# Mish of the first layer: from exp, log and six VectorE steps to one ScalarE table function

## Chip, cores and metric

The kernel runs on one core of one Trainium2 chip. The metric is device time in microseconds, the median of several executions. The engines are named as in the profile: PE is TensorE's matmul (PEld its weight load), DVE is VectorE, ACT is ScalarE, POOL is GpSimd, SP is SyncE, which here only issues DMAs.

## The reference

Three stages follow one another; x is 2304 tokens of 512.

```python
# attention over 4 x 8 heads of 576 tokens, blocks of 64, then
h = x @ w_in                                   # 512 -> 2048
sp = np.where(h > 20.0, h, np.log1p(np.exp(np.minimum(h, 20.0))))
g = h * np.tanh(sp)                            # mish
x2 = g @ w_out                                 # 2048 -> 512
# then an RMS norm and a gated layer: silu(xn @ w_gate) * (xn @ w_val) @ w_out2
```

The change is in the middle stage, the "first layer".

## The kernel before, in words

All matrices are kept as a high and a low part (fp32r), and each product is made of three passes (high x high, high x low, low x high). Attention ends at about 207 us, the first layer at about 600 us, and the gated layer follows.

The first layer walks over 6 chunks of 384 tokens. A chunk has 8 steps (`J1`), each for a pair of 128-wide tiles of the 2048 hidden columns; a step is numbered s = 8 * chunk + j, 48 steps in all. On PE, step s holds an up pair (L1405: 24 matmuls into two PSUM banks, 0 and 1 for even j, 2 and 3 for odd j) and then the down pair of step s - 2 (L1424: 24 matmuls into banks 4 to 7). So two steps of elementwise work can be in flight. Chunk 0 has its first up pair inside the end of attention and no down pair in its first two steps. Chunk 5 (`last`) also prepares the gated layer: after steps 40 and 44 two small matmuls (`mean_round`, L1434) give a mean of squares, which DVE reads (`mean_square`, L1035, semaphore `ms_eps`), ACT turns into a guess of the reciprocal root (`guess_rms`, Ln and Exp), and DVE sharpens, scales x2 (L1054) and splits it (`block_low`, L1067, semaphore `op_low`).

In a step before the change ACT takes exp of the two banks (`exp_h`, L693), DVE makes a numerator n in two instructions (L1003, L1005), ACT makes a reciprocal of n + 2 as Ln and Exp (`inverse`, L699, L701), DVE sharpens it in three instructions and multiplies by h, which it reads from the banks (L1015, L1018, L1021, L1025; semaphore `g_done`). Then comes the split of g: ACT copies it as the high part (`g_high`, L686, `gH_done`), DVE subtracts for the low part (`g_low`, L1029, `gL_done`). In both engines' orders, written out by hand, the split of step s - 1 stands inside step s.

The waits that matter are these. An up pair waits for `g_done` of the pair that had its banks two steps earlier. A down pair waits for `gL_done` of its own step. `g_high` of step s waits for `down_done` of step s - 2, because it writes the `gHL` buffer that this down pair reads. The first down pair of a chunk waits for `x2_out`, the evacuation of the chunk before (`evacuate_x2`, L707), which ACT does ahead of its work of j = 2. In chunk 5, the up tiles f = 3 and f = 11 (second of their pairs in steps 41 and 45) wait for `ms_eps`, because `mean_round` used bank 3.

After step 47's up pair, PE's order is: down pair 45, down pair 46, two products of the gated layer (`plain_product(0, f, 0)`, L1460, waiting for `op_low` 1), down pair 47, then the rest of the gated layer. The weights of that layer come by `load_wop` (SP), which waits for DVE's split of the weights two before (`weight_low1`, `weight_low2`); POOL adds them up on arrival (`weight_sums`, L563 to L568).

Chunks 1 to 4 are the body of a hardware loop of two turns on PE, ACT and DVE, two chunks per turn:

```python
with pe.Fori(0, CHUNKS // 2 - 1) as i:
    chunk1(2 * i + 1, 1)
    chunk1(2 * i + 2, 0)
```

Of the kernel before, what the change touches and what calls it, by code (L numbers as in the profile page):

```python
# [14 lines left out]
ALU = mybir.AluOpType  # L15
ACT = mybir.ActivationFunctionType
# [5 lines left out]
P = 128  # L22
# [9 lines left out]
N = 384  # L32
CHUNKS = TOKENS // N
# [6 lines left out]
WIDTH = [P * (t + 1) for t in range(4)] + [S]  # L40
STAT = (0, 2, 4, 6, 8)
MASKED = -float(2 ** 30)
EXP_MAX = 485165195.4


W_EARLY = 14
# [1 line left out]
J1 = F1 // 2  # L48
# [10 lines left out]
def need(eng, sem, value):  # L59

    if value > 0 if isinstance(value, int) else True:
        eng.wait_ge(sem, value)
# [17 lines left out]
def build(nc, q, k, v, w_in, w_out, w_gate, w_val, w_out2, rms_g, out):  # L80
# [8 lines left out]
    with ctx:  # L89
        def sb(name, shape, dt=F32, at=ctx):  # L90
            return at.enter_context(nc.sbuf_tensor(name, shape, dt))

        def sem(name):
            return ctx.enter_context(nc.semaphore(name))
# [78 lines left out]

        mlp1 = ExitStack()
        gHL = [sb(f"gHL{i}", [P, 2, 2, N], F32R, at=mlp1) for i in range(2)]
        elementwise = [sb(f"elementwise{i}", [P, 2 * N], at=mlp1) for i in range(5)]
        sb("apart", [P, 640], at=mlp1)
        x2sb = sb("x2sb", [P, DT, N], at=mlp1)
        mlp1.close()
        eb, ab, sharp = elementwise[0:2], elementwise[2:4], elementwise[4]  # L180
        sb("mlp_room", [P, 8 * N + 10 * N + 640 + DT * N])


# [13 lines left out]
        ps = ctx.enter_context(nc.psum_tensor("ps", [P, 8, 512], F32))  # L197
# [46 lines left out]
        xL_done = sem("xL_done")  # L244
        up_done = sem("up_done")
        down_done = sem("down_done")
        e_done = sem("e_done")
        d_done = sem("d_done")
        n_done = sem("n_done")
        ln_done = sem("ln_done")  # L250
        r_done = sem("r_done")
        sharpened = sem("sharpened")
        g_done = sem("g_done")
        gH_done = sem("gH_done")
        gL_done = sem("gL_done")
# [322 lines left out]
        def _(act):  # L578
# [38 lines left out]
            def x_high(c, par):  # L617

                act.wait_ge(xraw_in, 32 * c + 32)

                need(act, up_done, F1 * c - F1)
                act.activation(xHL[par][:, 0], xraw[:], ACT.Copy).then_inc(xH_done, 1)
# [59 lines left out]
            def g_high(s, j):  # L682
                act.wait_ge(g_done, s + 1)

                need(act, down_done, 2 * (s - 1))
                act.activation(gHL[j % 2][:, :, 0], ab[j % 2][:].rearrange("p (f n) -> p f n", f=2), ACT.Copy)\  # L686
                    .then_inc(gH_done, 1)

            def exp_h(s, j):
                act.wait_ge(up_done, 2 * s + 2)  # L690

                need(act, sharpened, 3 * s - 3)
                act.activation(eb[j % 2][:].rearrange("p (f n) -> p f n", f=2), ps[:, 2 * (j % 2):2 * (j % 2) + 2, 0:N],  # L693
                               ACT.Exp).then_inc(e_done, 1)

            def inverse(s, j):

                act.wait_ge(n_done, s + 1)
                act.activation(eb[j % 2][:], ab[j % 2][:], ACT.Ln, bias=2.0).then_inc(ln_done, 1)  # L699
                act.wait_ge(ln_done, s + 1)  # L700
                act.activation(eb[j % 2][:], eb[j % 2][:], ACT.Exp, scale=-1.0).then_inc(r_done, 1)  # L701

            def evacuate_x2(c):
                act.wait_ge(down_done, F1 * c + F1)

                act.wait_ge(x2_stored, 16 * c + 1)
                act.activation(x2sb[:], ps[:, 4:8, 0:N], ACT.Copy).then_inc(x2_out, 1)  # L707

            def chunk1(c, par, first=False, last=False):
                for j in range(J1):  # L710
                    s = J1 * c + j
                    if j == 2 and not first:
                        evacuate_x2(c - 1)
                    exp_h(s, j)
                    if last and j == 5:
                        block_high(0)
                    if j >= 1 or not first:
                        g_high(s - 1, j - 1)
                    if j == 3 and not last:
                        x_high(c + 1, 1 - par)  # L720
                    inverse(s, j)
                    if last and j in (0, 4):
                        guess_rms(j // 4)
                    if last and j == 5:
                        weight_high1(0)
                        weight_high2(0)


            chunk1(0, 0, first=True)
            with act.Fori(0, CHUNKS // 2 - 1) as i:  # L730
                chunk1(2 * i + 1, 1)
                chunk1(2 * i + 2, 0)
            chunk1(CHUNKS - 1, 1, last=True)
            LAST = CHUNKS * J1
            g_high(LAST - 1, J1 - 1)
            block_high(1)
            weight_high1(1)
            weight_high2(1)
# [147 lines left out]
        def _(dve):  # L886
# [107 lines left out]
                    probT_out(g, 1, pT2[:, 0], ring(g, PT2A), 0)  # L994
                    probT_out(g, 1, pT2[:, 1], ring(g, PT2B), 1)

            def mish_numerator(s, j):

                e, n = eb[j % 2][:], ab[j % 2][:]
                dve.wait_ge(e_done, s + 1)  # L1000

                need(dve, gL_done, s - 1)
                dve.tensor_scalar(n, e, EXP_MAX, 2.0, ALU.min, ALU.add).then_inc(d_done, 1)  # L1003
                dve.wait_ge(d_done, s + 1)
                dve.scalar_tensor_tensor(out=n, in0=e, scalar=EXP_MAX, in1=n, op0=ALU.min, op1=ALU.mult)\  # L1005
                    .then_inc(n_done, 1)

            def mish(s, j):

                n, r = ab[j % 2][:], eb[j % 2][:]  # L1010
                dve.wait_ge(r_done, s + 1)
                dve.wait_ge(n_done, s + 1)

                need(dve, sharpened, 3 * s)
                dve.scalar_tensor_tensor(out=sharp[:], in0=n, scalar=2.0, in1=r, op0=ALU.add, op1=ALU.mult)\  # L1015
                    .then_inc(sharpened, 1)
                dve.wait_ge(sharpened, 3 * s + 1)
                dve.scalar_tensor_tensor(out=sharp[:], in0=sharp[:], scalar=2.0, in1=r, op0=ALU.subtract, op1=ALU.mult)\  # L1018
                    .then_inc(sharpened, 1)
                dve.wait_ge(sharpened, 3 * s + 2)  # L1020
                dve.scalar_tensor_tensor(out=n, in0=sharp[:], scalar=-1.0, in1=n, op0=ALU.mult, op1=ALU.mult)\  # L1021
                    .then_inc(sharpened, 1)
                dve.wait_ge(sharpened, 3 * s + 3)
                g = n.rearrange("p (f n) -> p f n", f=2)
                dve.tensor_tensor(g, ps[:, 2 * (j % 2):2 * (j % 2) + 2, 0:N], g, ALU.mult).then_inc(g_done, 1)  # L1025

            def g_low(s, j):
                dve.wait_ge(gH_done, s + 1)
                dve.tensor_tensor(gHL[j % 2][:, :, 1], ab[j % 2][:].rearrange("p (f n) -> p f n", f=2),  # L1029
                                  gHL[j % 2][:, :, 0].bitcast(F32), ALU.subtract).then_inc(gL_done, 1)  # L1030

            def mean_square(c, bank):
# [54 lines left out]
            def chunk1(c, par, first=False, last=False):  # L1087
                for j in range(J1):
                    s = J1 * c + j
                    mish_numerator(s, j)  # L1090
                    if j >= 1 or not first:
                        g_low(s - 1, j - 1)
                    if j == 4 and not last:
                        x_low(c + 1, 1 - par)
                    if last:
                        if j == 0:
                            mean_square(0, 3)
                        if j == 1:
                            sharpen_rms(0)
                        if j in (2, 3):  # L1100
                            scale_x2(0, range(2 * j - 4, 2 * j - 2))
                        if j == 4:
                            mean_square(1, 3)
                        if j == 5:
                            sharpen_rms(1)
                        if j in (6, 7):
                            scale_x2(1, range(2 * j - 12, 2 * j - 10))
                        if j == 6:
                            weight_low1(0)
                            weight_low2(0)  # L1110
                        if j == 7:
                            block_low(0)
                    mish(s, j)

            dve.wait_ge(gvec_in, 16)
            chunk1(0, 0, first=True)
            with dve.Fori(0, CHUNKS // 2 - 1) as i:
                chunk1(2 * i + 1, 1)
                chunk1(2 * i + 2, 0)
            chunk1(CHUNKS - 1, 1, last=True)  # L1120
            LAST = CHUNKS * J1
            g_low(LAST - 1, J1 - 1)
            block_low(1)
            weight_low1(1)
            weight_low2(1)
# [188 lines left out]
        def _(pe):  # L1314
# [270 lines left out]
            for g in range(PAIRS + 1):  # L1585
                cur, last, more = g < PAIRS, g >= 1, g + 1 < PAIRS
                n = 8 * (g - 1)
# [59 lines left out]
                    probT(g, 2, 1, ring(g, PT2B), 0).then_inc(pT_ps, 1)  # L1647

            chunk1(0, 0, first=True)
            with pe.Fori(0, CHUNKS // 2 - 1) as i:  # L1650
                chunk1(2 * i + 1, 1)
                chunk1(2 * i + 2, 0)
            chunk1(CHUNKS - 1, 1, last=True)
# [38 lines left out]
```

## Time and profile before

| | us |
|---|---|
| median of 3 runs | 995.21 (994.45 to 995.66) |
| the profiled execution's own time | 995.41 |
| its span, first to last instruction | 993.5 |
| PE busy | 967.1 (97%) |
| DVE busy | 777.4 (78%) |
| ACT busy | 505.2 (51%) |
| POOL busy | 258.5 (26%) |

The busy shares are means over three stages with different limits. The time outside the span, 1.9 us, belongs to start and end. PE is busy nearly everywhere, so a change of the elementwise work can only move the time at the places where PE waits for it.

### The profile page before, as it was taken

The page shows a single profiled execution, that of the slowest core. Times are in us where ns is not written, and L with a number is a line of the kernel's source. Part 1 is how long each engine was busy: PE and PEld are TensorE (multiplying, and loading weights), DVE is VectorE, ACT ScalarE, POOL GpSimd, SP SyncE. Part 2 cuts the span into 40 slices and gives each one's busy share as a digit, 9 for nine tenths or more (in the row PEclk, how much of TensorE's full clock was granted, in tenths as well). Part 3 has the DMA queues.
Part 4 walks back from the last instruction along what each step waited for, and adds up shares of the span by engine and source line. Part 5 has one row for each costly group of instructions (what it writes and reads, how often), then busy time and mean ns, then how long its engine had stood idle before and what let it go on. Part 6 is the DMA issues. An engine that isn't in the chain of part 4 may idle for free.

```text
span 993.5 us, 17279 instructions
## 1 busy us (share of the span) xinstructions
PE 967.1 (97%) x6536; PEld 887.1 (89%) x6536; DVE 777.4 (78%) x1092; ACT 505.2 (51%) x867; POOL 258.5 (26%) x243
## 2 busy tenths in 40 slices
PE   7999999989999999999999999999999999999997
PEld 5777666679999999999999989998899998999986
DVE  6888888878778788788899997877868778676443
ACT  4555554524453444534444546656566665665432
POOL 4455457310000000000055015562025640156100
PEclk9999999989999999999999999999999999999999
DMA  7666765321001010010101105332153321332122
GB/s 183 154 167 160 196 168 160 94 66 33 1 33 33 33 32 1 32 32 25 50 19 39 36 22 181 100 92 66 42 191 96 108 63 54 104 99 85 32 64 64
DMA packets 136376, 79.71 MB, mean 80 GB/s; under 512 B 64240, under 2 KB 123760, under 8 KB 136304
## 3 DMA queue, kind: packets, MB, share of 16 engines
q1 hardware_dynamic: 134960, 78.18, 27.3%
q8 instruction: 47, 0.77, 0.3%
q10 hardware_dynamic: 1344, 0.56, 0.2%
q14 instruction: 25, 0.20, 0.1%
HBM read 64.49 MB, written 14.22 MB: 79 GB/s over the span
## 4 chain that ended last, share of the span: by engine, by line
PE 78%; DVE 14%; issue 3%; ACT 3%; DMA 1%; POOL 0%; ACTq 0%; DVEq 0%; SPq 0%; POOLq 0%
PE ps L1460 18%; PE ps L1405 14%; PE ps L1424 14%; PE ps L1565 14%; PE ps L1368 4%; PE ps L1375 4%; PE ps L1362 3%; PE ps L1350 2%; DVE elementwise L1018 1%; DVE wHL L1078 1%; DVE elementwise L1015 1%; DVE elementwise L1021 1%; DVE elementwise L1005 1%; PE ps L1382 1%; ACT wHL L668 1%
## 5 line engine op out<-in xcount | busy, mean ns | idle before, releaser
L1405 PE MATMUL ps<-xHL,w_in_slots 128*128 128x384 f32 x1152 | 198.1, 329 | 6.3 <-DVE elementwise L1025 6.3
L1405 PEld LDWEIGHTS ps<-xHL,w_in_slots 128*128 128x128 f32 x1152 | 190.7, 191 | 6.9 <-issue 4.4
L1424 PE MATMUL ps<-gHL,w_early 128*128 128x384 f32 x1008 | 172.4, 328 | 2.3 <-DVE gHL L1029 2.3
L1424 PEld LDWEIGHTS ps<-gHL,w_early 128*128 128x128 f32 x1008 | 166.5, 191 | 2.6 <-DVE gHL L1029 2.6
L1460 PE MATMUL ps<-xt,wHL 128*128 128x384 f32 x816 | 144.2, 326 | 0.0
L1565 PE MATMUL ps<-wo,uHL 128*128 128x512 f32 x648 | 140.8, 379 | 0.0
L1565 PEld LDWEIGHTS ps<-wo,uHL 128*128 128x128 f32 x648 | 122.3, 189 | 17.1
L1460 PEld LDWEIGHTS ps<-xt,wHL 128*128 128x128 f32 x816 | 134.4, 189 | 0.0
L1460 PE MATMUL ps<-xb,wHL 128*128 128x384 f32 x708 | 129.5, 328 | 3.1 <-DVE col L1191 2.8
L1460 PEld LDWEIGHTS ps<-xb,wHL 128*128 128x128 f32 x708 | 116.6, 189 | 6.8 <-DVE col L1191 5.7
L693 ACT ACTIVATE elementwise<-ps 128x768 f32<-128x768 f32 x48 | 38.9, 811 | 150.7 <-PE ps L1405 131.4
L592 ACT ACTIVATE prob<-ps,negmax 128x512 f32<-128x512 f32 (+3 forms) x128 | 66.1, 525 | 79.7 <-DVE negmax L912 79.7
L563 POOL TENSOR_TENSOR wop<-wop 128x256 f32<-128x256 f32 x34 | 32.1, 944 | 245.7 <-DMA wop<-in_moe_w_val 168.3
L541 POOL TENSOR_TENSOR ssq<-xr 128x384 f32<-128x384 f32 x2 | 3.1, 1573 | 306.5 <-DMA xr<-x_scratch 285.1
L941 DVE COPY pT<-ps 128x512 f32<-128x512 f32 (+3 forms) x128 | 67.3, 568 | 18.4 <-PE ps L1368 15.5
L1015 DVE SCALAR_TENSOR_TENSOR elementwise<-elementwise 128x768 f32<-128x768 f32 x48 | 47.7, 993 | 37.0 <-ACT elementwise L701 36.9
L806 ACT ACTIVATE uHL<-u 128x768 fp32r<-128x768 f32 x36 | 30.3, 841 | 65.1 <-PE ps L1565 65.1
L699 ACT ACTIVATE elementwise<-elementwise 128x768 f32<-128x768 f32 x48 | 40.5, 843 | 35.8 <-DVE elementwise L1005 35.8
L1231 DVE TENSOR_TENSOR uHL<-u,uHL 128x768 fp32r<-128x768 f32 x36 | 34.4, 956 | 30.4 <-ACT uHL L806 30.3
L1375 PEld LDWEIGHTS ps<-pT,raw_v 128*64 128x64 f32 x640 | 34.0, 136 | 24.3 <-DVE pT L941 22.9
L686 ACT ACTIVATE gHL<-elementwise 128x768 fp32r<-128x768 f32 x48 | 40.3, 841 | 29.4 <-DVE elementwise L1025 28.3
L912 DVE TENSOR_REDUCE negmax<-ps 128x2 f32<-128x1024 f32 (+1 forms) x64 | 50.9, 818 | 5.0 <-PE ps L1362 4.0
(144 smaller groups left out, 1569.0 us busy)
## 6 DMA issues: line engine op xcount, KB each, us to landing
wop<-in_moe_w_gate SPq DMA_DIRECT2D x36, 256.0 KB, 3.4
wop<-in_moe_w_val SPq DMA_DIRECT2D x36, 256.0 KB, 3.3
wo_raw<-in_moe_w_out SPq DMA_DIRECT2D x36, 256.0 KB, 3.5
xraw<-x_scratch SPq DMA_DIRECT2D x12, 384.0 KB, 4.3
x_scratch<-x2sb SPq DMA_DIRECT2D x6, 768.0 KB, 3.2
xr<-x_scratch SPq DMA_DIRECT2D x6, 768.0 KB, 6.8
out_x<-osb SPq DMA_DIRECT2D x17, 256.0 KB, 3.7
raw_q<-in_q SPq DMA_DIRECT2D x32, 128.0 KB, 3.1
```

The lines of the kernel that those rows point to most:

```text
L592: e = act.activation(prob[t][:, p], ps[:, 2 * (i % 2) + p, c0:c0 + WIDTH[t]], ACT.Exp, bias=negmax[:, st:st + 1], accum_out=rowsum[:, st:s ...
L686: act.activation(gHL[j % 2][:, :, 0], ab[j % 2][:].rearrange("p (f n) -> p f n", f=2), ACT.Copy)\
L699: act.activation(eb[j % 2][:], ab[j % 2][:], ACT.Ln, bias=2.0).then_inc(ln_done, 1)
L912: m = dve.tensor_reduce(negmax[:, STAT[t]:STAT[t] + 2], ps[:, b:b + 2, c0:c0 + WIDTH[t]], AX_X, ALU.max, negate=True)
L941: dve.tensor_copy(dst, src).then_inc(pT_out, 1)
L1015: dve.scalar_tensor_tensor(out=sharp[:], in0=n, scalar=2.0, in1=r, op0=ALU.add, op1=ALU.mult)\
L1368: tr = pe.transpose(ps[:, bank, at + P * j:at + P * j + P], prob[t][:, p, P * j:P * j + P], ident[:])
L1375: mm = pe.matmul(ps[64 * p:64 * p + 64, PVB, P * t:P * t + P], raw_v[g % 2][:, j, p, :], rhs, start=j == 0, stop=j == t, skip_group_check= ...
L1405: mm = pe.matmul(ps[:, f % 4, 0:N], w[:, b, t], alternate(xHL[par][:, a, t]), start=n == 0, stop=n == 11, skip_group_check=True)
L1424: mm = pe.matmul(ps[:, 4 + t, 0:N], slot_of(f)[:, b, t * P:(t + 1) * P], alternate(gHL[f // 2 % 2][:, f % 2, a]), start=f == 0 and n == 0, ...
L1460: mm = pe.matmul(ps[:, bank, 0:N], wHL[n % 2][:, k, b, i * P:(i + 1) * P], alternate(x[:, a, i]), start=start and i == 0 and m == 0, stop= ...
L1565: mm = pe.matmul(ps[:, OUT_BANK[i]], uHL[t % 2][:, a, i * P:(i + 1) * P], alternate(wo[t % 3][:, b]), start=f == 0 and m == 0, stop=f == F ...
```

## The change

Mish becomes one ScalarE activation that reads the two banks and writes a tile `g_raw`; six DVE and three ACT instructions of a step go, with their semaphores, and one ACT instruction comes. The split of g moves from the next step into the step itself, on both engines. The three hardware loops become Python loops, so that chunks 1 to 4 are written out as instructions. `g_raw` has its own place in memory, given by a larger `apart`.

```diff
--- before.py
+++ after.py
@@ -40,7 +40,6 @@
 WIDTH = [P * (t + 1) for t in range(4)] + [S]
 STAT = (0, 2, 4, 6, 8)
 MASKED = -float(2 ** 30)
-EXP_MAX = 485165195.4
 
 
 W_EARLY = 14
@@ -173,11 +172,10 @@
 
         mlp1 = ExitStack()
         gHL = [sb(f"gHL{i}", [P, 2, 2, N], F32R, at=mlp1) for i in range(2)]
-        elementwise = [sb(f"elementwise{i}", [P, 2 * N], at=mlp1) for i in range(5)]
-        sb("apart", [P, 640], at=mlp1)
+        sb("apart", [P, 6 * N + 640], at=mlp1)
+        g_raw = [sb(f"g_raw{i}", [P, 2, N], at=mlp1) for i in range(2)]
         x2sb = sb("x2sb", [P, DT, N], at=mlp1)
         mlp1.close()
-        eb, ab, sharp = elementwise[0:2], elementwise[2:4], elementwise[4]
         sb("mlp_room", [P, 8 * N + 10 * N + 640 + DT * N])
 
 
@@ -244,12 +242,6 @@
         xL_done = sem("xL_done")
         up_done = sem("up_done")
         down_done = sem("down_done")
-        e_done = sem("e_done")
-        d_done = sem("d_done")
-        n_done = sem("n_done")
-        ln_done = sem("ln_done")
-        r_done = sem("r_done")
-        sharpened = sem("sharpened")
         g_done = sem("g_done")
         gH_done = sem("gH_done")
         gL_done = sem("gL_done")
@@ -683,22 +675,14 @@
                 act.wait_ge(g_done, s + 1)
 
                 need(act, down_done, 2 * (s - 1))
-                act.activation(gHL[j % 2][:, :, 0], ab[j % 2][:].rearrange("p (f n) -> p f n", f=2), ACT.Copy)\
+                act.activation(gHL[j % 2][:, :, 0], g_raw[j % 2][:], ACT.Copy)\
                     .then_inc(gH_done, 1)
 
-            def exp_h(s, j):
+            def mish(s, j):
                 act.wait_ge(up_done, 2 * s + 2)
 
-                need(act, sharpened, 3 * s - 3)
-                act.activation(eb[j % 2][:].rearrange("p (f n) -> p f n", f=2), ps[:, 2 * (j % 2):2 * (j % 2) + 2, 0:N],
-                               ACT.Exp).then_inc(e_done, 1)
-
-            def inverse(s, j):
-
-                act.wait_ge(n_done, s + 1)
-                act.activation(eb[j % 2][:], ab[j % 2][:], ACT.Ln, bias=2.0).then_inc(ln_done, 1)
-                act.wait_ge(ln_done, s + 1)
-                act.activation(eb[j % 2][:], eb[j % 2][:], ACT.Exp, scale=-1.0).then_inc(r_done, 1)
+                need(act, gL_done, s - 1)
+                act.activation(g_raw[j % 2][:], ps[:, 2 * (j % 2):2 * (j % 2) + 2, 0:N], ACT.Mish).then_inc(g_done, 1)
 
             def evacuate_x2(c):
                 act.wait_ge(down_done, F1 * c + F1)
@@ -711,14 +695,12 @@
                     s = J1 * c + j
                     if j == 2 and not first:
                         evacuate_x2(c - 1)
-                    exp_h(s, j)
+                    mish(s, j)
                     if last and j == 5:
                         block_high(0)
-                    if j >= 1 or not first:
-                        g_high(s - 1, j - 1)
+                    g_high(s, j)
                     if j == 3 and not last:
                         x_high(c + 1, 1 - par)
-                    inverse(s, j)
                     if last and j in (0, 4):
                         guess_rms(j // 4)
                     if last and j == 5:
@@ -727,12 +709,11 @@
 
 
             chunk1(0, 0, first=True)
-            with act.Fori(0, CHUNKS // 2 - 1) as i:
+            for i in range(CHUNKS // 2 - 1):
                 chunk1(2 * i + 1, 1)
                 chunk1(2 * i + 2, 0)
             chunk1(CHUNKS - 1, 1, last=True)
             LAST = CHUNKS * J1
-            g_high(LAST - 1, J1 - 1)
             block_high(1)
             weight_high1(1)
             weight_high2(1)
@@ -994,39 +975,9 @@
                     probT_out(g, 1, pT2[:, 0], ring(g, PT2A), 0)
                     probT_out(g, 1, pT2[:, 1], ring(g, PT2B), 1)
 
-            def mish_numerator(s, j):
-
-                e, n = eb[j % 2][:], ab[j % 2][:]
-                dve.wait_ge(e_done, s + 1)
-
-                need(dve, gL_done, s - 1)
-                dve.tensor_scalar(n, e, EXP_MAX, 2.0, ALU.min, ALU.add).then_inc(d_done, 1)
-                dve.wait_ge(d_done, s + 1)
-                dve.scalar_tensor_tensor(out=n, in0=e, scalar=EXP_MAX, in1=n, op0=ALU.min, op1=ALU.mult)\
-                    .then_inc(n_done, 1)
-
-            def mish(s, j):
-
-                n, r = ab[j % 2][:], eb[j % 2][:]
-                dve.wait_ge(r_done, s + 1)
-                dve.wait_ge(n_done, s + 1)
-
-                need(dve, sharpened, 3 * s)
-                dve.scalar_tensor_tensor(out=sharp[:], in0=n, scalar=2.0, in1=r, op0=ALU.add, op1=ALU.mult)\
-                    .then_inc(sharpened, 1)
-                dve.wait_ge(sharpened, 3 * s + 1)
-                dve.scalar_tensor_tensor(out=sharp[:], in0=sharp[:], scalar=2.0, in1=r, op0=ALU.subtract, op1=ALU.mult)\
-                    .then_inc(sharpened, 1)
-                dve.wait_ge(sharpened, 3 * s + 2)
-                dve.scalar_tensor_tensor(out=n, in0=sharp[:], scalar=-1.0, in1=n, op0=ALU.mult, op1=ALU.mult)\
-                    .then_inc(sharpened, 1)
-                dve.wait_ge(sharpened, 3 * s + 3)
-                g = n.rearrange("p (f n) -> p f n", f=2)
-                dve.tensor_tensor(g, ps[:, 2 * (j % 2):2 * (j % 2) + 2, 0:N], g, ALU.mult).then_inc(g_done, 1)
-
             def g_low(s, j):
                 dve.wait_ge(gH_done, s + 1)
-                dve.tensor_tensor(gHL[j % 2][:, :, 1], ab[j % 2][:].rearrange("p (f n) -> p f n", f=2),
+                dve.tensor_tensor(gHL[j % 2][:, :, 1], g_raw[j % 2][:],
                                   gHL[j % 2][:, :, 0].bitcast(F32), ALU.subtract).then_inc(gL_done, 1)
 
             def mean_square(c, bank):
@@ -1087,9 +1038,7 @@
             def chunk1(c, par, first=False, last=False):
                 for j in range(J1):
                     s = J1 * c + j
-                    mish_numerator(s, j)
-                    if j >= 1 or not first:
-                        g_low(s - 1, j - 1)
+                    g_low(s, j)
                     if j == 4 and not last:
                         x_low(c + 1, 1 - par)
                     if last:
@@ -1110,16 +1059,14 @@
                             weight_low2(0)
                         if j == 7:
                             block_low(0)
-                    mish(s, j)
 
             dve.wait_ge(gvec_in, 16)
             chunk1(0, 0, first=True)
-            with dve.Fori(0, CHUNKS // 2 - 1) as i:
+            for i in range(CHUNKS // 2 - 1):
                 chunk1(2 * i + 1, 1)
                 chunk1(2 * i + 2, 0)
             chunk1(CHUNKS - 1, 1, last=True)
             LAST = CHUNKS * J1
-            g_low(LAST - 1, J1 - 1)
             block_low(1)
             weight_low1(1)
             weight_low2(1)
@@ -1647,7 +1594,7 @@
                     probT(g, 2, 1, ring(g, PT2B), 0).then_inc(pT_ps, 1)
 
             chunk1(0, 0, first=True)
-            with pe.Fori(0, CHUNKS // 2 - 1) as i:
+            for i in range(CHUNKS // 2 - 1):
                 chunk1(2 * i + 1, 1)
                 chunk1(2 * i + 2, 0)
             chunk1(CHUNKS - 1, 1, last=True)
```

## Rows read from the trace of the kernel before

**Rows 1.** The page: the span, and the chain that ended last by engine.
```profile
span 993.5 us, 17279 instructions
...
PE 78%; DVE 14%; issue 3%; ACT 3%; DMA 1%; POOL 0%; ACTq 0%; DVEq 0%; SPq 0%; POOLq 0%
```
**Rows 2.** Windows of chunks 0 to 4: stretch, length, busy by engine, clock, DMA.
```profile
277.00:402.00 125.00, 125.00 (x771) 125.00 (x770) 102.72 (x115) 57.56 (x69) 0.00 (x0) 1.00 0.08 26
402.00:527.00 125.00, 125.00 (x771) 125.00 (x770) 106.06 (x115) 58.57 (x71) 13.46 (x9) 1.00 0.08 32
```
**Rows 3.** Timeline of PE at the layer's start: start, length, work, [idle before].
```profile
207.36 4.17 PE L1405 MATMUL ps<-xHL,w_in_slots 128*128 128x384 f32 x24
215.63 6.57 PE L1405 MATMUL ps<-xHL,w_in_slots 128*128 128x384 f32 x24 [4.11 <-DVE elementwise L1025]
222.04 4.06 PE L1424 MATMUL ps<-gHL,w_early 128*128 128x384 f32 x24
```
**Rows 4.** Timeline of PE in chunk 5 and at the layer's end.
```profile
522.34 0.52 PE L1434 MATMUL ps<-ssqHL,mean_w 128*128 128x384 f32 x2
...
542.19 4.06 PE L1424 MATMUL ps<-gHL,w_early 128*128 128x384 f32 x24
548.41 4.17 PE L1405 MATMUL ps<-xHL,w_in_slots 128*128 128x384 f32 x24 [2.15 <-DVE elementwise L1025]
...
576.16 4.06 PE L1424 MATMUL ps<-gHL,w_early 128*128 128x384 f32 x24
582.50 5.77 PE L1424 MATMUL ps<-gHL,w_early 128*128 128x384 f32 x24 [2.27 <-DVE gHL L1029]
588.11 4.06 PE L1460 MATMUL ps<-xb,wHL 128*128 128x384 f32 x24
592.01 4.06 PE L1424 MATMUL ps<-gHL,w_late 128*128 128x384 f32 x24
```
**Rows 5.** Windows after two of PE's gaps; the granted clock is third from the end.
```profile
215.60:219.00 3.40, 3.37 (x11) 3.40 (x12) 2.45 (x4) 2.46 (x3) 0.00 (x0) 0.50 0.67 221
...
582.50:585.50 3.00, 3.00 (x9) 3.00 (x10) 3.00 (x3) 0.30 (x1) 1.53 (x2) 0.50 0.00 0
```
**Rows 6.** Groups of ACT by line: busy, mean ns of one, idle before and releasers.
```profile
L686 ACT ACTIVATE gHL<-elementwise 128x768 fp32r<-128x768 f32 x48 | 40.3, 841 | 29.4 <-DVE elementwise L1025 28.3 <-PE ps L1424 1.0
L693 ACT ACTIVATE elementwise<-ps 128x768 f32<-128x768 f32 x48 | 38.9, 811 | 150.7 <-PE ps L1405 131.4 <-DVE elementwise L1021 18.2 <-DVE elementwise L1015 1.0
...
L707 ACT ACTIVATE x2sb<-ps 128x1536 f32<-128x1536 f32 x6 | 8.6, 1440 | 0.7 <-PE ps L1424 0.7
...
L796 ACT ACT_TABLE_LOAD x1 | 1.3, 1283 | 0.0
```
**Rows 7.** Timeline of ACT where the first layer begins.
```profile
206.74 0.81 ACT L693 ACTIVATE elementwise<-ps 128x768 f32<-128x768 f32 x1 [8.12 <-PE ps L1405]
```
**Rows 8.** Timeline of DVE in chunk 5.
```profile
523.26 0.55 DVE L1035 TENSOR_SCALAR ms<-ps 128x384 f32<-128x384 f32 x1
...
550.60 1.15 DVE L1054 SCALAR_TENSOR_TENSOR xr<-xr,gvec,rms 128x384 f32<-128x384 f32 x2
...
564.16 0.95 DVE L1029 TENSOR_TENSOR gHL<-elementwise,gHL 128x768 fp32r<-128x768 f32 x1
...
574.64 0.69 DVE L1084 TENSOR_TENSOR wHL<-wop,wHL 128x512 fp32r<-128x512 f32 x1
...
580.97 1.48 DVE L1029 TENSOR_TENSOR gHL<-elementwise,gHL 128x768 fp32r<-128x768 f32 x1
582.37 2.08 DVE L1054 SCALAR_TENSOR_TENSOR xr<-xr,gvec,rms 128x384 f32<-128x384 f32 x2
584.37 1.75 DVE L1067 TENSOR_TENSOR xb<-xr,xb 128x1536 fp32r<-128x1536 f32 x1
```
**Rows 9.** Timeline of POOL: the first weight sums of the gated layer.
```profile
579.38 0.85 POOL L563 TENSOR_TENSOR wop<-wop 128x256 f32<-128x256 f32 x1 [33.82 <-DMA wop<-in_moe_w_gate]
...
583.00 1.04 POOL L568 TENSOR_TENSOR wop<-wop 128x256 f32<-128x256 f32 x1
```
## Prediction

> **What bounds the kernel now.** I read the page first: nearly four fifths of the chain that ended last is PE, and DVE has 14% [rows 1]. That share of DVE is no price: a chain that is followed back can run through an engine that kept pace with PE. So the next view was busy time by stretch. In chunks 0 to 4 PE is busy in every microsecond (125.00 of 125.00, twice), with DVE at 103 to 106 and ACT at 58 [rows 2]. The reader should see that the layer's body is bound by matmuls, and that taking nine instructions out of each step buys nothing there. The two turns of the hardware loop run from about 265 to 390 and 390 to 515 us, so the jump back and the exit lie inside these windows: PE loses nothing at them.
>
> So I looked on PE's timeline for places where a pair does not follow the one before by 3.90 us (588.11 to 592.01 is such a regular pair [rows 4]). There are three in the layer, and each ends with a DVE instruction that the change removes or moves.
>
> - Gap A, at the start: the third up pair waits 4.11 us for the first mish, and its own matmuls then run 6.41 us instead of 3.90 [rows 3], because the granted clock is 0.50 (1.2 instead of 2.4 GHz) after the idle stretch [rows 5].
> - Gap B, in chunk 5, where DVE has the norm as well: 2.15 us, and hardly any slowing after it [rows 4].
> - Gap C, at the end: down pair 46 waits 2.27 us for `g_low`, and takes 5.61 us to the next start instead of 3.90 [rows 4], again at clock 0.50 [rows 5].
>
> **Removed work, at gaps A and B.** Without gap A the down pair that began at 222.04 would begin at 207.36 + 2 * 3.90 = 215.16: 6.88 us. For that, the first mish must end before 207.36 + 3.90 = 211.26. No Mish runs in the kernel before. The nearest row is exp on the same banks and the same shape, 811 ns [rows 6]; I take it. As the upper bound I take all three ACT passes that it replaces, 0.81 + 2 * 0.84 = 2.5 us; a lower price than 0.81 changes nothing. The table has to be loaded, 1.283 us [rows 6]. ACT was idle for 8.12 us until its first banks at 206.74 [rows 7], so the load may be hidden; if it comes after the wait, mish ends at 206.74 + 1.28 + 0.81 = 208.8, and by the upper bound at 210.5. Both are in time, so the gap goes whole either way. The following copy and low part (0.84 and 0.95) end by 212.3 at worst, and the down pair wants them at 215.16.
>
> Gap B falls likewise, since banks are free 1.0 us after their up pair: 548.41 - 546.09 = 2.32, plus 0.1 for the pair's 4.17 against 4.06 [rows 4]: 2.42 us. A step's one Mish and one copy leave ACT far below 7.80 us.
>
> **The moved split.** This is the part to be careful with. `g_high` of step s used to run a step later, when down pair s - 2 had long been read. Now it stands in step s itself and has to wait for that pair, the one PE runs right after up pair s. Let E be the time at which PE starts that down pair. A pair's result comes 0.16 after the next pair's start (4.06 against 3.90 [rows 4]) and a handover takes some 0.05 (580.97 + 1.48 to 582.50 [rows 4, 8]), so I use 0.2. Mish runs from E + 0.2 to E + 1.0; `g_high` cannot start before E + 3.90 + 0.2 = E + 4.1 and ends at E + 4.95; `g_low` ends at E + 5.9, and what stands behind it on DVE starts then.
>
> For the down pairs this costs nothing: down pair s starts at E + 15.6. Behind `g_high` on ACT stand the evacuation of a chunk, E + 4.9 to 6.35 by its 1.44 us [rows 6], wanted at E + 7.8, and the Mish of the next step, due at E + 8.0. Both are covered, the first by 1.45 us only. Two places are not covered.
>
> *The norm's mean.* After steps 40 and 44, `mean_square` stands behind `g_low` on DVE. Count from T, the start of `mean_round` (522.34 [rows 4]), where down pair s - 2 has just ended: `g_high` T + 0.2 to 1.05, `g_low` to T + 2.0, `mean_square` 0.55 [rows 8] to T + 2.55, handover T + 2.6. PE comes to f = 3 after two small matmuls and 12 of a pair, at T + 0.35 + 1.95 = T + 2.3. So there are two new waits of 0.3: -0.6 us.
>
> *The end.* E is 576.16 for step 47. PE would want `op_low` for `plain_product` after down pairs 45 and 46, at E + 7.8. On DVE `g_low`, two scalings and `block_low` come after E + 4.95. Alone on the memory they take about 0.87, 1.06 and 1.75, which ends at E + 8.65 (the two scalings and `g_low` alone: 550.60 and 564.16 [rows 8]). But POOL's first weight sums fall on them. They began 4.05 us after the end of L1084 (574.64 + 0.69 to 579.38) and lasted until 584.04 [rows 8, 9]. In the new order L1084 of step 46 ends at E - 7.8 + 5.9 + 1.06 + 1.2 = E + 0.35, so the sums run from E + 4.4 to E + 9.1. Beside the same sums `g_low` and the scalings took 1.40 and 2.00 to the next start [rows 8]. So `block_low` starts near E + 8.35 and ends near E + 10.1 to 10.3, and PE starts `plain_product` at E + 10.3: a new wait of 2.5 us in place of the old one of 2.27 before down pair 46.
>
> What the clock does then is uncertain. Idle stretches of 4.11 and 2.27 brought the fall to 1.2 GHz, one of 2.15 did not [rows 3 to 5]. 2.5 us is on the falling side, so I take gap C's loss of 1.7. Down pair 47 then starts at E + 10.3 + 3.9 + 1.7 = E + 15.9, against 592.01 = E + 15.85 before [rows 4]: gap C is given back whole. Without the fall it is 1.7 better; with DVE undisturbed, E + 8.75 + 3.9 + 0.1 = E + 12.75, it is 3.1 better.
>
> **Loops written out.** PE has no gap at the jump back nor in the straight-line first turn [rows 2]. The change replaces one turn's fetch by another of the same kind; I cost it at 0, covered by PE's own 125 us of matmuls per turn.
>
> **Sum.** 6.88 + 2.42 - 0.6 + 0 = 8.7 us. What follows the layer is carried by PE and only shifts. 995.41 - 8.7 = 986.7; the median of the runs is 0.2 below the profiled execution, so 986.5.
>
> **Rivals.**
> 1. Same, but the new wait at the end is short or the clock holds through it. For it: gap B of 2.15 us passed without a fall. Against: the collision with POOL is worked out from rows of the same instructions. Saving 8.7 + 1.7 = 10.4 to 8.7 + 3.1 = 11.8: 983.4 to 984.8.
> 2. Table switches become a wait. `guess_rms` needs Ln and Exp between two Mishes, in steps 40 and 44. If Ln, Exp and Mish each need a load of length L after `ms_eps` at T + 2.55, Mish 41 ends at T + 2.55 + 3L + 1.03 + 0.81, and copy and evacuation (0.84, 1.44) at T + 6.7 + 3L. PE wants the evacuation after three more pairs, T + 0.65 + 3 * 3.9 = T + 12.35. It decides from L = 1.9 us on; the row has 1.28 [rows 6], which leaves 1.8 us. At twice the row, 2.57, as if each load emptied the engine first, the wait is 6.7 + 7.7 - 12.35 = 2.05 us and the time 988.5. The Trainium skill, ScalarE: Activation LUTs, section "What ACT_TABLE_LOAD costs", gives about 2.66 us for each switch with its drain, and by it this rival would be the result, at an estimated 988.8. The trace shows the load at 1.283 us and no drain beside it [rows 6], so I keep to the row.
> 3. Slower: Mish takes much longer than a one-pass function. ACT's chunk of 8 steps has 62.4 us; 8 copies, an evacuation and the high part of the next x (about 1.5) leave 52.7, so ACT bounds the layer from 6.6 us per Mish on. To eat the saving and 2 us more over 48 steps it must take 6.8; at 7.0 the time is 986.5 + 48 * 0.4 = 1005.7. Against it: both ACT rows of 768 elements, exp and copy, have 0.81 and 0.84 [rows 6].
> 4. No change: the clock stays at 1.2 GHz for some 17 us after the new wait and takes 8.7 back. After the longer gap A it was up again within 6.4 us.
>
> **How the numbers follow.** The forecast with small shifts in the gated layer's own waits has 0.52; rival 1 0.30, rival 2 0.07, rival 3 0.03, rival 4 0.04, and 0.04 is left for a larger gain. The range 983.4 to 989.2 holds the forecast, rival 1 and rival 2. Its lower end is the bound without POOL's disturbance, its upper end a slow clock with a wait one microsecond longer, or rival 2. Differences under 0.2% (2 us) can hardly be told from no change. Faster: 0.52 + 0.30 + 0.07 + 0.04 = 0.93; same 0.04; slower 0.03.
>
> **What would show it.** PE's third up pair starts at 211.3 and not at 215.6, with clock 1.00 behind it; no gap at the `g_done` waits of chunk 5; two waits of about 0.3 us on `ms_eps`; PE idle before L1460's first product for about 2.5 us, with POOL's L563 to L568 beside DVE's `g_low` and `block_low`. DVE's busy share in chunks 0 to 4 falls far below its 0.82 to 0.85 with no effect there. It is wrong if the idle stretch at the start stays, if PE waits for the evacuation at a chunk's third step, or if the ACT rows of Mish are over 2.5 us.

## The result, and the profile after

The changed kernel takes 985.18 us (median of 6 runs, 982.8 to 987.29) against 995.43; the ratio is 0.9897 with a 95% interval of 0.9882 to 0.9911, clear of no change. The profiled execution took 985.47 us with a span of 983.6. The forecast was 986.5, range 983.4 to 989.2.

The page of the changed kernel, its span and its chain by engine: PE's share rose from 78% to 90% and DVE's fell from 14% to 6% ([rows 1] before).

```profile
span 983.6 us, 16525 instructions
...
PE 90%; DVE 6%; ACT 1%; issue 1%; DMA 1%; POOL 0%; ACTq 0%; SPq 0%; DVEq 0%; POOLq 0%
```

Windows of the changed kernel, columns as in [rows 2]: two chunks in the middle, the start of the layer, and the matmuls after the new wait at the end.

```profile
277.00:402.00 125.00, 125.00 (x771) 125.00 (x771) 18.68 (x18) 31.91 (x36) 0.00 (x0) 1.00 0.08 27
206.00:215.00 9.00, 9.00 (x72) 8.83 (x71) 2.14 (x3) 3.37 (x5) 1.27 (x1) 1.00 0.23 68
...
577.50:580.50 3.00, 2.96 (x12) 2.96 (x13) 3.00 (x4) 0.34 (x1) 0.00 (x0) 0.64 0.00 0
```

DVE falls from 102.72 to 18.68 us busy in the same 125 us, and PE has 125.00 in both. All that DVE work was off the path. (The windows of [rows 2] begin inside chunk 1; in the kernel before, PE is busy in all of the 316 us from 226 to 542, so the reading holds for the rest of chunk 0 as well.) At the start PE is now busy throughout, at full clock; at the end it runs at 0.64 after a wait.

PE's timeline of the changed kernel, the places that answer to [rows 3] and [rows 4]:

```profile
206.84 8.07 PE L1352 MATMUL ps<-xHL,w_in_slots 128*128 128x384 f32 x48
214.74 4.06 PE L1371 MATMUL ps<-gHL,w_early 128*128 128x384 f32 x24
...
515.04 0.52 PE L1381 MATMUL ps<-ssqHL,mean_w 128*128 128x384 f32 x2
515.40 4.48 PE L1352 MATMUL ps<-xHL,w_in_slots 128*128 128x384 f32 x24
519.71 4.06 PE L1371 MATMUL ps<-gHL,w_late 128*128 128x384 f32 x24
...
567.28 7.96 PE L1371 MATMUL ps<-gHL,w_early 128*128 128x384 f32 x48
577.54 5.85 PE L1407 MATMUL ps<-xb,wHL 128*128 128x384 f32 x24 [2.29 <-DVE xb L1018]
583.23 4.07 PE L1371 MATMUL ps<-gHL,w_late 128*128 128x384 f32 x24
```

Two up pairs follow one another at the start (one row of 48 matmuls): gap A is gone. Gap B is gone too. Gap C has moved: PE now runs 48 matmuls without a break (down pairs 45 and 46) and then waits 2.29 us for `block_low`. Counted from the start of one pair to the start of the next, so that a pair ends where its successor starts, the 9.9 us by which the span is shorter divide so:

| stretch | before | after | gain |
|---|---|---|---|
| first instruction to the second up pair | 207.36 | 206.84 | 0.52 |
| to the first down pair (gap A) | 14.68 | 7.90 | 6.78 |
| to the first `mean_round` | 300.30 | 300.30 | 0.00 |
| the two pairs behind a `mean_round` | 2 x 4.25 | 2 x 4.67 | -0.84 |
| the rest of chunk 5 to the end of step 47's up pair (gap B in it) | 45.32 | 42.90 | 2.42 |
| from there to down pair 47 (gap C) | 15.85 | 15.95 | -0.10 |
| to the last instruction | 401.49 | 400.37 | 1.12 |

### The profile page after: what moved, and what is told of

Its sections match the earlier page's. It is cut to its first block, busy times and chain, and to the rows that moved or that the text cites. A ratio compares the mean times of both kernels' runs of the same rounds, so it can differ in the third digit from the quotient of the medians.

```text
span 983.6 us, 16525 instructions
## 1 busy us (share of the span) xinstructions
PE 965.8 (98%) x6536; PEld 885.6 (90%) x6536; DVE 518.2 (53%) x804; ACT 436.7 (44%) x778; POOL 252.1 (26%) x243
## 4 chain that ended last, share of the span: by engine, by line
PE 90%; DVE 6%; ACT 1%; issue 1%; DMA 1%; POOL 0%; ACTq 0%; SPq 0%; DVEq 0%; POOLq 0%
PE ps L1407 19%; PE ps L1352 19%; PE ps L1371 19%; PE ps L1512 14%; PE ps L1322 4%; PE ps L1315 4%; PE ps L1309 4%; PE ps L1297 2%; PE ps L1329 1%; DVE wHL L1029 1%; PE ps L1557 1%; DVE wHL L1035 1%; ACT wHL L660 1%; PE ps L1305 1%; PE ps L1277 1%
## 5 line engine op out<-in xcount | busy, mean ns | idle before, releaser
L980 DVE TENSOR_TENSOR gHL<-g_raw,gHL 128x768 fp32r<-128x768 f32 x48 | 47.2, 983 | 300.6 <-ACT gHL L678 300.6
L1352 PE MATMUL ps<-xHL,w_in_slots 128*128 128x384 f32 x1152 | 195.8, 327 | 0.3
L1352 PEld LDWEIGHTS ps<-xHL,w_in_slots 128*128 128x128 f32 x1152 | 188.3, 189 | 1.0 <-DVE ms L986 0.9
L678 ACT ACTIVATE gHL<-g_raw 128x768 fp32r<-128x768 f32 x48 | 40.5, 843 | 140.8 <-PE ps L1371 140.7
L685 ACT ACTIVATE g_raw<-ps 128x768 f32<-128x768 f32 x48 | 38.9, 810 | 126.4 <-PE ps L1352 126.4
L1309 PE MATMUL ps<-kT,qT 64*128 64x512 f32 (+3 forms) x256 | 49.6, 484 | 0.0
```

What stands on the lines that cost most here:

```text
L678: act.activation(gHL[j % 2][:, :, 0], g_raw[j % 2][:], ACT.Copy)\
L980: dve.tensor_tensor(gHL[j % 2][:, :, 1], g_raw[j % 2][:], gHL[j % 2][:, :, 0].bitcast(F32), ALU.subtract).then_inc(gL_done, 1)
L1309: mm = pe.matmul(ps[:, b + p, c0:c0 + w], qT[par][rows, P * t:P * t + P], kT[par][rows, 0:w], start=False, stop=True, skip_group_check=True)
L1352: mm = pe.matmul(ps[:, f % 4, 0:N], w[:, b, t], alternate(xHL[par][:, a, t]), start=n == 0, stop=n == 11, skip_group_check=True)
```

## Experiments

Each ran beside the kernel before on its chip, the first four together and the next three together. Times are medians. Between groups, ratios to the kernel before compare better than times.

**The control (`control`).** The changed kernel again.

> The changed kernel itself, as a control beside the other versions. Theory: ratio to the kernel before near 0.990; in its profile PE waits about 2.3 us for block_low ahead of plain_product, and 0.4 us twice for mean_square.

984.58 us, ratio 0.9884 (0.9866 to 0.9903). Its profiled execution waits 2.37 us before `plain_product`, with 16.02 us from the end of step 47's up pair to down pair 47, and 0.42 us at each of the two `mean_square` reads, as expected. Its second up pair started at 208.12, not 206.84 us: the same program ends attention at times 1.3 us apart, so differences of that size between the spans of single executions say nothing.

**The norm ahead of the split (`norm_first`).** DVE's order in chunk 5 alone:

```diff
-                    g_low(s, j)
+                    if not last:
+                        g_low(s, j)
...
                         if j == 7:
                             block_low(0)
+                        g_low(s, j)
```

> Only DVE's order in chunk 5 is changed: the norm's work of a step (mean_square, scaling, block_low, weights) stands ahead of g_low. Theory (what stands behind the moved split is late): both waits on mean_square go (2 x 0.42 us) and the wait of 2.3 us before plain_product goes with the slow clock behind it (10.26 + 5.69 us from step 47's end to down pair 47 become 7.8 + 3.9, 4.25 us less): 5.1 us below the control, near 980. Rival (the wait is POOL's doing or the weights', not the order's): under 2 us below the control.

980.93 us, ratio 0.9852 (0.9831 to 0.9872), 3.65 us below the control; its slowest run (981.68) is faster than the control's fastest (983.51). PE's timeline of this kernel, around the second place (the pair behind the first `mean_round` started at 515.66 and its successor 3.90 later, so the first wait is gone as well):

```profile
566.71 7.96 PE L1373 MATMUL ps<-gHL,w_early 128*128 128x384 f32 x48
574.51 4.06 PE L1409 MATMUL ps<-xb,wHL 128*128 128x384 f32 x24
578.41 4.06 PE L1373 MATMUL ps<-gHL,w_late 128*128 128x384 f32 x24
```

No wait is left: 11.70 us to down pair 47, 4.32 less than the control's 16.02, beside 0.84 for the two waits on `mean_square`. In the profiles that is the expected 5.1 us. The medians differ by less; the clock at this place, below, is a likely part of it, since not every execution of the control need have paid for the slow clock. POOL's sums still fall on DVE's work here (563.72 to 567.87), and the scalings still take 2.00 us to the next start:

```profile
565.19 2.08 DVE L1005 SCALAR_TENSOR_TENSOR xr<-xr,gvec,rms 128x384 f32<-128x384 f32 x2
```

Yet PE does not wait. So the order on DVE is what makes PE wait; POOL only lengthens the wait that this order leaves, by how much is shown under "POOL held back".

**The split late again (`late_split`).** On ACT and DVE copy and low part go back to the next step:

```diff
-                    g_high(s, j)
+                    if j >= 1 or not first:
+                        g_high(s - 1, (j - 1) % 2)
...
-                    g_low(s, j)
+                    if j >= 1 or not first:
+                        g_low(s - 1, (j - 1) % 2)
```

The last split follows after the last chunk, on both engines.

> The moved split is undone: copy and low part of step s stand again in step s + 1 on ACT and DVE, Mish and the written-out loops stay. Theory: the copy never waits for a down pair, the same three waits go, 5.1 us below the control, near 980, and ACT's idle time before the copy, 141 us, goes. Rival (having the split early is worth something by itself, so undoing it costs): at the control or above.

980.26 us, ratio 0.9846 (0.9826 to 0.9866), 4.32 below the control. ACT's groups by line, the copy in the changed kernel and then in this one:

```profile
L678 ACT ACTIVATE gHL<-g_raw 128x768 fp32r<-128x768 f32 x48 | 40.5, 843 | 140.8 <-PE ps L1371 140.7
```

```profile
L678 ACT ACTIVATE gHL<-g_raw 128x768 fp32r<-128x768 f32 x48 | 40.2, 837 | 2.4 <-PE ps L1375 2.4
```

The idle time before the copy, 2.9 us per step, all ended by a down pair, is gone, and so are the three waits of PE: the two pairs behind a `mean_round` take 4.26 and 4.25 us, and from the end of step 47's up pair (565.76) to down pair 47 there are 11.70:

```profile
573.56 4.06 PE L1411 MATMUL ps<-xb,wHL 128*128 128x384 f32 x24
577.46 4.06 PE L1375 MATMUL ps<-gHL,w_late 128*128 128x384 f32 x24
```

The early split bought nothing. This version and the one before it beat both kernels; the two cannot be told apart.

**POOL held back (`pool_held`).** POOL's first weight sums wait for `block_low`:

```diff
                     if n >= PLAIN:
                         pool.wait_ge(w_low_s, n - PLAIN + 1)
+                    else:
+                        pool.wait_ge(op_low, 1)
```

> POOL holds its first weight sums back until block_low is done; DVE's order stays. Theory: g_low, the two scalings and block_low run undisturbed and end 8.65 us after step 47's up pair instead of 10.2, PE's wait is about 0.95 us instead of 2.3, and if the clock holds, the time is 1.5 + 1.8 = 3.3 us below the control, near 982. Rival (DVE's slow rows have another cause): no change.

983.07 us, ratio 0.9871 (0.9851 to 0.9891). PE's timeline of this kernel, then DVE's:

```profile
568.62 7.96 PE L1373 MATMUL ps<-gHL,w_early 128*128 128x384 f32 x48
577.40 4.17 PE L1409 MATMUL ps<-xb,wHL 128*128 128x384 f32 x24 [0.81 <-DVE xb L1020]
581.40 4.06 PE L1373 MATMUL ps<-gHL,w_late 128*128 128x384 f32 x24
```

```profile
574.53 1.14 DVE L1007 SCALAR_TENSOR_TENSOR xr<-xr,gvec,rms 128x384 f32<-128x384 f32 x2
575.59 3.42 DVE L1020 TENSOR_TENSOR xb<-xr,xb 128x1536 fp32r<-128x1536 f32 x2
```

With POOL out of the way the scalings take 1.06 us to the next start (2.01 in the control), and PE starts 1.81 us after `block_low` (2.33 in the control). `plain_product` starts 8.78 us after step 47's up pair (8.75 expected) and down pair 47 after 12.78 (12.75): 3.24 us below the control's profile. About half of that is POOL's slowing of DVE, the other half the clock, which does not fall here. The medians lie only 1.5 apart, within what this measurement leaves open; the rows, not the medians, show the effect.

**Only the loops written out (`unroll_only`).** The kernel before with its three hardware loops turned into Python loops.

> The kernel before with its three hardware loops written out and nothing else. Theory: the jump costs PE nothing, so ratio 1.000 within 0.002. Rival (a jump costs a fetch, or the longer code does): more than 2 us to either side.

995.42 against 995.15 us, ratio 0.9995 (0.9984 to 1.0007): nothing. The other half alone, Mish inside hardware loops, was not tried.

**Mish four times over, in every step (`mish_four`).**

```diff
+                for k in range(3):
+                    act.activation(g_raw[j % 2][:], ps[:, 2 * (j % 2):2 * (j % 2) + 2, 0:N], ACT.Mish)\
+                        .then_inc(again, 1)
+                    act.wait_ge(again, 3 * s + k + 1)
                 act.activation(g_raw[j % 2][:], ps[:, 2 * (j % 2):2 * (j % 2) + 2, 0:N], ACT.Mish).then_inc(g_done, 1)
```

> The changed kernel with Mish run four times over in every step, each pass from the banks, 3.25 us instead of 0.81 us. Theory: ACT has 7.8 us per step and PE does not wait for it: the time of the changed kernel within 1 us, near 985; the first Mish ends 3.3 us after its banks, still 0.5 to 1.2 us before the third up pair wants them. Rival (Mish's length is on the path): 48 x 2.4 = 117 us more in the extreme, or some us at the start.

983.38 us, ratio 0.9887 (0.987 to 0.9903), within the noise the changed kernel's 0.9897; the time is 1.8 us below the 985.18 of another group, where within 1 us was expected. Its ACT timeline in step 0, then PE's at the end of the layer and the window behind the wait:

```profile
204.86 2.50 ACT L687 ACTIVATE g_raw<-ps 128x768 f32<-128x768 f32 x3 [6.82 <-PE ps L1357]
207.39 0.81 ACT L690 ACTIVATE g_raw<-ps 128x768 f32<-128x768 f32 x1
```

```profile
565.93 7.96 PE L1376 MATMUL ps<-gHL,w_early 128*128 128x384 f32 x48
576.23 4.17 PE L1412 MATMUL ps<-xb,wHL 128*128 128x384 f32 x24 [2.33 <-DVE xb L1023]
580.23 4.06 PE L1376 MATMUL ps<-gHL,w_late 128*128 128x384 f32 x24
```

```profile
576.20:579.00 2.80, 2.77 (x17) 2.78 (x18) 2.80 (x4) 0.80 (x2) 0.00 (x0) 1.00 0.00 0
```

3.34 us of Mish per step are free, so the table function's own length does not matter here up to that. The rows also show something that was not asked: nearly the same wait, 2.33 us, and this time the clock stays at 1.00 and down pair 47 follows after 4.00 instead of 5.69 us.

**The first Mish late (`late_first`).** Step 0 alone runs Mish eleven times (`range(10 if s == 0 else 0)` passes ahead of the last).

> The changed kernel with Mish run eleven times over in step 0 alone, so that its banks come free about 9 us after their up pair, as in the kernel before. Theory: gap A comes back, PE waits about 4.3 us at the third up pair and then runs it at the lower clock level: 6.8 us more than the changed kernel, near 992. Rival (the gain comes from elsewhere, the wait at the start is made up later): less than 2 us more.

992.72 us, ratio 0.9975 (0.9963 to 0.9986); against the changed kernel's 985.18 from another group that is 7.5 us more, 7.8 by the two ratios, where 6.8 was expected. PE's timeline at the start of the layer:

```profile
208.29 4.17 PE L1357 MATMUL ps<-xHL,w_in_slots 128*128 128x384 f32 x24
217.05 6.54 PE L1357 MATMUL ps<-xHL,w_in_slots 128*128 128x384 f32 x24 [4.59 <-ACT g_raw L690]
223.43 4.06 PE L1376 MATMUL ps<-gHL,w_early 128*128 128x384 f32 x24
```

From the second up pair to the first down pair there are 15.14 us instead of 7.90: 7.24, of which the idle stretch is 4.59 and most of the rest the pair's slow clock (6.38 instead of 3.90). Nothing later makes it up. That is gap A, restored by one late buffer and nothing else.

**Longer table switches (`switch_long`).** After the guess of the reciprocal root ACT runs three tiny passes that need a table each:

```diff
+                for k, func in enumerate((ACT.Silu, ACT.Exp, ACT.Silu)):
+                    act.activation(spare[:], zero[:], func).then_inc(idle_pass, 1)
+                    act.wait_ge(idle_pass, 3 * c + k + 1)
```

> The changed kernel with three more table switches behind the guess of the reciprocal root in steps 40 and 44 (Silu, Exp, Silu on one element per partition, into a spare tile): about 3 x 1.28 us of loads and 0.6 us of tiny passes more on ACT before Mish 41 and 45. Theory: the copy of step 41 has 1.75 us to spare and the evacuation behind it 1.45, so PE waits about 1.4 us for the evacuation of chunk 4 after step 42's up pair, and not at all after step 45; some 1.4 us more than the changed kernel, near 986. Rival (there is more room, table switches in this chunk are free up to this length): no new wait. Rival (ACT falls behind for good): several us more, and waits in later steps too.

986.95 us, ratio 0.9904 (0.9879 to 0.9929): the medians cannot tell 1.4 us from nothing, so the rows must. ACT and PE in steps 41 and 42 of this kernel:

```profile
526.41 0.81 ACT L690 ACTIVATE g_raw<-ps 128x768 f32<-128x768 f32 x1
527.25 0.84 ACT L683 ACTIVATE gHL<-g_raw 128x768 fp32r<-128x768 f32 x1
528.00 1.43 ACT L696 ACTIVATE x2sb<-ps 128x1536 f32<-128x1536 f32 x1
```

```profile
524.17 4.06 PE L1357 MATMUL ps<-xHL,w_in_slots 128*128 128x384 f32 x24
529.48 4.17 PE L1376 MATMUL ps<-gHL,w_early 128*128 128x384 f32 x24 [1.25 <-ACT x2sb L696]
```

The down pair starts 5.31 instead of 3.90 us after the up pair: 1.41 us late, where 1.4 was expected, and nowhere else. Mish 41 ended some 4.5 us later than in the changed kernel, counted from `mean_round`. So the changed kernel's own switches have some 3.1 us of room: 1.75 before the copy of step 41 could start anyway, and the evacuation's 1.45 behind it.

## Why the prediction was right, point by point

*Gap A.* Taken at 6.88, measured 6.78. ACT's timeline of the changed kernel shows why the table load costs nothing: it runs while ACT is idle, not after the wait, and Mish takes exp's time (0.81 us both, [rows 6]).

```profile
198.11 1.28 ACT L685 ACT_TABLE_LOAD   x1
206.21 0.81 ACT L685 ACTIVATE g_raw<-ps 128x768 f32<-128x768 f32 x1 [6.82 <-PE ps L1352]
207.05 0.84 ACT L678 ACTIVATE gHL<-g_raw 128x768 fp32r<-128x768 f32 x1
```

*Gap B.* 2.42, measured 2.42. Both figures rest on one profile of the kernel before, so the exact hit is partly luck: the loops-only kernel, with the same elementwise work, waits 1.99 us there with a clock of 0.55 behind it (rows below), and the gap costs 3.93. That kernel's end takes less in turn, 15.29 instead of 15.85. No experiment takes gap B away alone; that it is gone is read from PE's timeline, where the wait on L1025 has no successor.

*The moved split.* The mechanism was right: the copy waits for the down pair in every step, and what DVE has behind `g_low` is late. The two waits on `mean_square` were taken at 0.3 us and measured 0.42. `late_split` and `norm_first` remove them and the wait at the end.

*The end.* `plain_product` was put at 10.3 us after step 47's up pair and came after 10.26, but two terms of that were off and cancelled. DVE and POOL in the changed kernel:

```profile
572.32 0.96 DVE L980 TENSOR_TENSOR gHL<-g_raw,gHL 128x768 fp32r<-128x768 f32 x1 [4.51 <-ACT gHL L678]
573.19 2.09 DVE L1005 SCALAR_TENSOR_TENSOR xr<-xr,gvec,rms 128x384 f32<-128x384 f32 x2
575.21 3.94 DVE L1018 TENSOR_TENSOR xb<-xr,xb 128x1536 fp32r<-128x1536 f32 x2
```

```profile
571.63 0.73 POOL L555 TENSOR_TENSOR wop<-wop 128x256 f32<-128x256 f32 x1 [34.38 <-DMA wop<-in_moe_w_gate]
...
574.84 1.03 POOL L560 TENSOR_TENSOR wop<-wop 128x256 f32<-128x256 f32 x1
```

`g_low` did not slow (0.87 to the next start, 1.40 was taken), the scalings did (2.02, as taken), and `block_low` lost the rest: it began at 575.21 and PE started at 577.54, 2.3 us where some 1.9 was taken (1.81 with POOL held back). POOL's sums ended at 575.87, in its first third.

The step "2.5 us is on the falling side" did not hold as a reason. The clock did fall in this execution (0.64), but it did not in `mish_four` after 2.33 us of idle time, and the loops-only kernel shows a fall after 1.99 us in chunk 5:

```profile
549.50 5.85 PE L1405 MATMUL ps<-xHL,w_in_slots 128*128 128x384 f32 x24 [1.99 <-DVE elementwise L1025]
555.19 4.06 PE L1424 MATMUL ps<-gHL,w_early 128*128 128x384 f32 x24
```

Forecast and rival 1 are thus two outcomes of one kernel, 1.7 us apart, and which comes is not settled by the length of the wait. It fits that the runs' median lies between the two; that the clock is also part of why they scatter is likely, but not shown. The mean clock of each of the six runs points that way without saying at which place it fell: 0.998 at 982.8 and 983.78 us, 0.997 at 984.9 and 987.29, 0.995 at 985.47 and 986.54. In the profiled execution (985.47) it was also 0.91 over the first 20 us, where the control's had 1.00.

*The gated layer.* "Only shifts" was nearly right: it took 1.12 us less in this execution (the last stretch of the table), and attention 0.52 less; the control's last stretch took 400.91 us, 0.54 more than this execution of the same program. The terms of the sum together gave 8.26 where 8.7 was forecast. The other 1.64 of the span's 9.9 lies outside them, and is chance as far as the runs show: over all ten profiles the second up pair starts between 205.49 and 208.39 us, and the last stretch takes 399.5 to 401.5, with 400.8 in the loops-only kernel, which has the old elementwise work. So of the medians' 10.25 us (995.43 - 985.18), against 8.7 forecast, the terms explain 8.26, or 9.95 in an execution whose clock holds at the end (1.69 more). The range's upper end, 989.2, follows from neither of its two reasons: one microsecond more on 986.5 is 987.5, and rival 2 has 988.5.

*Loops at 0.* Shown by `unroll_only`.

*Rival 2.* All loads are in the trace. The 1.45 us to spare that "The moved split" gave the evacuation were right: it ended at 526.06, and PE wanted it at 527.51. The 1.8 us of rival 2 were not what decided, because only two of the three loads come behind `ms_eps`, and the copy waits for its down pair longer than for the loads. ACT's timeline of the changed kernel in steps 40 and 41:

```profile
516.16 1.28 ACT L621 ACT_TABLE_LOAD   x1
517.64 0.52 ACT L621 ACTIVATE rms<-ms 128x384 f32<-128x384 f32 x1 [0.19 <-DVE ms L986]
518.18 1.28 ACT L623 ACT_TABLE_LOAD   x1
519.47 0.52 ACT L623 ACTIVATE rms<-rms 128x384 f32<-128x384 f32 x1
520.01 1.28 ACT L685 ACT_TABLE_LOAD   x1
521.31 0.82 ACT L685 ACTIVATE g_raw<-ps 128x768 f32<-128x768 f32 x1
523.87 0.84 ACT L678 ACTIVATE gHL<-g_raw 128x768 fp32r<-128x768 f32 x1 [1.75 <-PE ps L1371]
524.62 1.44 ACT L691 ACTIVATE x2sb<-ps 128x1536 f32<-128x1536 f32 x1
```

Between Ln's end (518.16) and Exp's start (519.47) lie 1.31 us, so a switch costs its load and nothing more, and the first load runs during a wait. The Trainium skill, ScalarE: Activation LUTs, section "What ACT_TABLE_LOAD costs", has about 2.66 us per switch with a drain; here the measurement decides, and the drain does not show. Mish 41 ended 1.75 us before the copy could start anyway.

*Rivals 3 and 4* are out: Mish takes 810 ns, `mish_four` bears 3.34 us, and the clock is up again soon after the new wait: the pair behind it runs 5.69 us to its successor (577.54 to 583.23), which takes 3.89 and so runs at full speed.

## What to carry to other kernels

Shortening an elementwise chain pays only where the matmul engine stands waiting for it, which here was three places in a layer of 390 us; find them on its timeline and price each with and without a slow clock behind it. When an operation is moved earlier in an in-order queue, look up what it then waits for and what stands behind it: the early split saved nothing, and undoing it gave some 4 us more. And check whether late work in the queue, here the norm's, is more urgent than the regular work before it.

## What was not expected of the hardware

The clock's fall does not follow from the length of the idle stretch alone: 1.99 us (`unroll_only`), 2.27 (before), 2.29 (changed), 2.37 (`control`) and 2.39 (`late_first`) brought it, 1.83 (`unroll_only`), 2.15 (before) and 2.33 (`mish_four`) did not. What else decides is open.

DVE and POOL slow one another unevenly. `pool_held` shows POOL's part, since there POOL alone was changed. The other way round is read from two kernels that differ in more: POOL's first sums of squares, 9 instructions, took 9.5 us (491.92 to 501.46) in the changed kernel, where DVE is busy for 4.99 of the 17 us from 485, and 14.1 us (496.85 to 510.94) before, where it is busy for 14.21 of the 15 us from 496. And beside POOL the same `g_low` took 0.96 us in the changed kernel, 1.32 in `norm_first` and 1.48 before [rows 8].
